# The wait for the last landing of the output moved from the end of Pool's program to the end of DVE's

## The edit

The last wait on `y_out` leaves Pool's program and is put behind the last `scale_y` in DVE's. There it is followed by an increment of the semaphore `dve_passed`, which `wait_loop` issues when `apart` is given.

```diff
             tiles, base = last_expert(dve)
             scale_y(base + tiles)
+            wait_loop(dve, y_out, 16 * (base + tiles + 1), apart=dve_passed)
 
         def dispatch(pool):
...
             tiles, base = last_expert(pool)
             store(base + tiles, 2 * (base + tiles) + 2)
-            wait_loop(pool, y_out, 16 * (base + tiles + 1))
```

## What the kernel has to compute

```python
attn_out = attn(q, k, v, n_global, n_local)        # (2, 8, 768, 64), local window and global keys
x = attn_out.transpose(0, 2, 1, 3).reshape(2, 768, 512)
u = x + ((x.transpose(0, 2, 1) @ U) @ V).transpose(0, 2, 1)
x = u + relu(u @ w_ch1) @ w_ch2
logits = x @ w_gate                                # 8 experts, one for each row
for b in range(2):
    for s in range(768):
        e = argmax(logits[b, s]) if s == 0 or local_gate[b, s] < 0.5 else prev_e
        prev_e = e
        out[b, s] = softmax(logits[b, s])[e] * (relu(x[b, s] @ w1[e]) @ w2[e])
```

## Where the time went without the edit

| | |
|---|---|
| time, median of 3 runs | 610.84 us |
| time of the profiled execution | 610.67 us |
| span of the profiled execution | 608.8 us |
| PE busy | 587.0 us (96%) |
| DVE busy | 279.0 us (46%) |
| Pool busy | 125.2 us (21%) |
| output stores (`out_dram<-ys,give`) | 15, 19.3 us on Pool |
| chain of waits | PE 80%, Pool 7%, DVE 4%, issue 3% |

### Its profile

The page is one execution under the profiler, slowest core; times in us unless marked ns, Lnnn a source line. Parts: engine busy times, 40 slices in busy tenths (PEclk is TensorE's granted clock), DMA queues, the critical chain, the costliest instruction groups (busy, mean ns, idle before and its releaser), DMA issues.

```text
span 608.8 us, 9641 instructions
## 1 busy us (share of the span) xinstructions
PE 587.0 (96%) x3282; PEld 516.9 (85%) x3283; DVE 279.0 (46%) x623; ACT 242.6 (40%) x423; POOL 125.2 (21%) x160
## 2 busy tenths in 40 slices
PE   4999999999999999999999999999999999999994
PEld 4999898988889989899989988987788788778783
DVE  6566476544421131211232357549227845784711
ACT  6988685333211111120111332332127654773521
POOL 2999991000000000000000000010312213131121
PEclk9999998999999999999999999999999999999998
DMA  8586721542001000100004151264116948494011
GB/s 320 221 311 262 292 96 38 174 137 70 0 1 53 0 1 0 53 1 0 1 26 165 70 205 37 87 211 169 62 43 212 337 142 289 148 346 167 30 41 33
DMA packets 25178, 73.87 MB, mean 121 GB/s; under 512 B 2815, under 2 KB 4367, under 8 KB 25136
## 3 DMA queue, kind: packets, MB, share of 16 engines
q1 hardware_dynamic: 22128, 65.37, 30.2%
q0 software_dynamic: 2592, 7.62, 3.7%
q10 hardware_dynamic: 416, 0.33, 0.2%
HBM read 67.02 MB, written 7.08 MB: 122 GB/s over the span
## 4 chain that ended last, share of the span: by engine, by line
PE 80%; POOL 7%; DVE 4%; issue 3%; DMA 2%; ACT 1%; SPq 1%; DVEq 1%; ACTq 0%; POOLq 0%
PE bank L506 65%; POOL k_parts L1857 3%; POOL q_parts L1854 2%; DVE wbuf L668 2%; PE bank L550 2%; PE bank L1195 2%; PE bank L1562 2%; DMA q_raw<-in_qT_dram 2%; PE bank L573 2%; POOL k_parts L1865 1%; PE bank L1574 1%; PE bank L1596 1%; PE bank L587 1%; PE bank L1595 1%; PE bank L1162 1%
## 5 line engine op out<-in xcount | busy, mean ns | idle before, releaser
L506 PE MATMUL bank<-uT,wbuf 128*128 128x384 f32 x768 | 148.6, 342 | 0.0
L506 PE MATMUL bank<-wbuf,hid 128*128 128x512 f32 x576 | 145.3, 397 | 0.0
L506 PEld LDWEIGHTS bank<-uT,wbuf 128*128 128x128 f32 x768 | 137.3, 189 | 7.8 <-issue 3.3
L506 PEld LDWEIGHTS bank<-wbuf,hid 128*128 128x128 f32 x576 | 105.6, 188 | 20.4 <-issue 0.7
L759 ACT ACTIVATE hid<-bank 128x384 fp32r<-128x384 f32 x64 | 31.5, 492 | 224.0 <-PE bank L506 224.0
L803 DVE SCALAR_TENSOR_TENSOR hid<-bank,hid 128x384 fp32r<-128x384 f32 x64 | 35.7, 558 | 174.7 <-ACT hid L759 174.7
L506 PE MATMUL bank<-wbuf,hT 128*128 128x512 f32 x360 | 90.6, 399 | 2.3 <-DVE hT L1331 2.3
L506 PE MATMUL bank<-wbuf,xT 128*128 128x512 f32 x360 | 88.8, 394 | 0.0
L506 PEld LDWEIGHTS bank<-wbuf,hT 128*128 128x128 f32 x360 | 65.2, 188 | 15.8 <-DVE wbuf L668 2.0
L506 PEld LDWEIGHTS bank<-wbuf,xT 128*128 128x128 f32 x360 | 66.3, 188 | 13.1
L1767 DVE CUSTOM_DVE_ANT_0 TS<-bank,bias 128x256 f32<-128x256 f32 (+1 forms) x96 | 34.6, 399 | 30.9 <-PE bank L1562 30.7
(11 more groups left out here) (227 smaller groups left out, 619.8 us busy)
## 6 DMA issues: line engine op xcount, KB each, us to landing
raw<-in_w_dram SPq DMA_DIRECT2D x32, 512.0 KB, 3.3
late_raw<-in_w_dram SPq DMA_DIRECT2D x32, 512.0 KB, 5.6
raw<-in_w_ch_dram SPq DMA_DIRECT2D x16, 512.0 KB, 3.9
k_raw<-in_kT_dram SPq DMA_DIRECT2D x7, 960.0 KB, 4.8
vs<-in_vw_dram SPq DMA_DIRECT2D x8, 715.0 KB, 7.6
q_raw<-in_qT_dram SPq DMA_DIRECT2D x7, 768.0 KB, 6.6
mixed<-x SPq DMA_DIRECT2D x12, 256.0 KB, 2.1
q_raw<-in_qT_dram SPq DMA_DIRECT2D x3, 256.0 KB, 4.5
```

The source lines that it names most:

```text
L506: last = pe.matmul(dst, lhs[a], rhs[b_], start=start and i == 0, stop=stop and i == 2)
```

## Timing with the edit

The kernel needs nearly the same time, 0.24% less.

| | before | after |
|---|---|---|
| time, median of 18 runs each | 610.88 us | 609.44 us |
| time of the profiled execution | 610.67 us | 608.62 us |
| span of the profiled execution | 608.8 us | 606.6 us |
| issue of the last store begins | 602.88 us | 602.29 us |
| from there to the span's end | 5.92 us | 4.31 us |

The kernel after takes 0.9976 of the time before (95% interval 0.9965 to 0.9987), 1.44 us less by the medians. The two spans differ by 2.2 us: 1.6 us behind the start of the last store's issue, where the change acts, and 0.59 us ahead of it, where both programs have the same instructions.

A forecast was written before the change was run, and what follows sets the result against it. The prediction took only the 4.9 us tail behind the last store's issue as movable, bounded by that store's landing. From 610.84 us it took off 0.4 us for a quicker ending, giving 610.4 us, range 609.0 to 611.1 us.

The forecast's parts named there:

- the tail behind the last store's issue: Kernel's end: the 4.9 us from the end of the last store's issue on Pool to the span's end; only this can move.
- The mechanism: Behind the last store: Pool ends its own program while the transfer still runs, DVE does the waiting; estimated gain 0.4 us.
- The landing: Last store's arrival, put at about 606.15 us by an earlier gather's 3.27 us; neither engine can pass the wait sooner.
- The tail behind the landing: From the landing to the span's end: at most 2.65 us for waking, ending the waiting engine's program and closing the block.
- the size of the gain: At the kernel's end: 0.66 us if Pool's 0.89 and DVE's 0.23 us reactions stand for the endings; lowered to 0.4 us.
- The rival on the faster side: Pool's program ending costs over a microsecond, hidden under the last transfer: 609.4 us or less; faster by over 0.2% had 0.28.
- one within 0.2%: Whole kernel: a time within 0.2% of the kernel before, chance 0.66.
- The way to slower: At the closing: Pool's ending waits for its DMA anyhow, DVE's reaction follows, another 0.89 us: 612.1 us; slower had 0.06.

## Looking back

### Why the prediction was right in its direction and short in its size

The main cause: Pool's closing DRAIN, the instruction with which its program ends, took 2.77 us. It stood behind the wait for the last landing and now runs beside the transfer. Putting the wait back on Pool alone, with DVE's kept, brought the stretch from the start of the last store's issue to the span's end from 4.31 back to 5.94 us and the time to 610.96 us. The sum by the rows: before, 2.7 us to the landing, 0.2 us for wake and branch, 2.77 us of DRAIN, 0.2 us of closing, 5.9 us. After, 1.02 us of issue, 3.1 us until the DRAIN is over, 0.2 us of closing, 4.3 us; the landing at 2.7 us is inside. The difference is 1.6 us in the traces and 1.44 us in the medians.

- The prediction said that only the tail behind the last store's issue can move. That held. The store also began 0.59 us earlier in the profile after, but that isn't shown to be an effect of the change: with the wait back on Pool it began at 602.36 us, near the 602.29 us of the kernel after, and without any wait at 603.15 us. The two traces show where time of this size comes from. The next rows are stretches of 1 us, with length, busy times of PE, PEld, DVE, ACT and Pool, granted clock, DMA share and GB/s; the kernel before, then the kernel after:

```profile
102.00:103.00 1.00, 0.50 (x4) 0.50 (x4) 0.45 (x1) 0.62 (x1) 0.00 (x0) 0.89 0.00 0
103.00:104.00 1.00, 1.00 (x6) 1.00 (x6) 0.00 (x0) 0.00 (x0) 0.00 (x0) 0.50 0.06 16
105.00:106.00 1.00, 1.00 (x4) 1.00 (x4) 0.33 (x3) 0.00 (x0) 0.00 (x0) 0.50 0.00 0
```

```profile
102.00:103.00 1.00, 0.38 (x4) 0.25 (x3) 0.69 (x2) 0.86 (x1) 0.00 (x0) 1.00 0.00 0
103.00:104.00 1.00, 1.00 (x10) 1.00 (x10) 0.10 (x1) 0.00 (x0) 0.00 (x0) 1.00 0.06 16
105.00:106.00 1.00, 1.00 (x7) 1.00 (x6) 0.40 (x2) 0.00 (x0) 0.00 (x0) 1.00 0.00 0
```

  In the kernel before PE ran at half its clock, 1.2 instead of 2.4 GHz, from about 103 to 106 us; in the kernel after it didn't. PE had been busy without a gap from 80 to 100 us in both, and lacked about 1.1 us of work between 100 and 105 us in both, so that gap alone doesn't tell when the clock falls. One group of four matmuls began at 98.29 us before and at 98.54 us after; a group of nine behind the slow stretch began at 113.45 and 112.78 us. The kernel after thus won 0.9 us there, in work that the change doesn't touch.
- The mechanism, that Pool ends its own program while the transfer runs and another engine waits, was right: with the wait on DVE, on ACT and on no engine the stretch was 4.31, 4.34 and 4.35 us.
- The landing was put 3.27 us behind the issue's start, after a gather that PE waited for. The store's own landing came after 2.7 us. The tail behind the landing was thus 3.2 us and not the 2.65 us that the prediction called the most.
- The step that failed is the size of the gain. It was taken from the engines' reactions in mid-stream, 0.89 us on Pool less 0.23 us on DVE, and the 0.66 us were cut to 0.4 us. These are times to react to a semaphore and to begin the next work; ending a program is another thing. Pool's ending measured 2.77 us as one DRAIN, against 17 ns on DVE behind its wait. Of it 1.6 us ended up hidden, about the 1.7 us between the end of the store's issue and the landing.
- The rival on the faster side, an ending of Pool's program of more than a microsecond that hides under the transfer, is what happened. It was priced at 609.4 us or less and the kernel took 609.44 us, but the nearness is luck: an ending of just over a microsecond gives 609.8 us, and no row stood behind the difference. With 0.28 the faster outcome was held for less likely than one within 0.2%, which had 0.66. The rows that settle it were in the trace before: the sequencers' rows of the block's closing, which busy times and the timeline leave out.
- The way to slower, Pool's ending waiting for its DMA anyhow with DVE's reaction behind it, did not come. With a memset of 1.00 us behind the store Pool's DRAIN ended 2.1 us behind the landing instead of 1.4 us, and in the kernel after DVE was done 1.3 us ahead of Pool.

The Trainium skill, VectorE: DVE Perf Modes, section The DRAIN you can't avoid, tells of DRAINs of the preamble and postamble that the runtime adds, about 12 ns, constant, on all five engines. The DRAINs of this trace stand on lines of the program itself, so they need not be the same. Those at the start on DVE, ACT, SP and TensorE (7 to 10 ns) and DVE's behind its wait (17 ns) are about as short. Pool's are not, with 194 ns at the start and 2772 ns at the end, nor are those that stand behind work still running, 139 ns on ACT, 764 ns on DVE and 2702 ns on TensorE.

### What to carry to other kernels

Look at the sequencers' rows of the program's closing before judging a change at its end, and ask for each engine what it still has to do once the last wait is passed. Ask too whether its DRAIN only spans work that is still running, as PE's 2702 ns did, or comes on top of it, as Pool's did. Where Pool has issued work and then waits last, give the wait to an engine whose closing is short, or let Pool drain ahead of the wait: the first brought the stretch from the start of the last store's issue to the end from 5.92 to 4.31 us, the second to 4.70 us. Such a gain is bounded by the transfer that hides it, and moving the wait has no more to give here: Pool's DRAIN now ends last, and taking the wait out altogether won nothing more. Whether a drain ahead of the last store, in the 4.9 us for which Pool is idle before it, would make the closing one shorter was not tried.

### What the runs showed of the hardware

- Idle time doesn't pay Pool's DRAIN. Before, Pool's last issue had ended at 603.90 us, the landing was at 605.6 us, and the DRAIN that began at 605.8 us still took 2.77 us; with a memset of 1.00 or 1.43 us ahead of it, it ended 2.78 us behind the memset. It seems to be work that starts only when the DRAIN runs.
- It is paid once. A second DRAIN on Pool, behind the first and a passed wait on a semaphore, took 47 ns. Pool's DRAIN at the start of the program, behind small memsets and with no indirect DMA yet, took 194 ns. Whether the 2.8 us come from indirect DMAs, of which Pool had issued 32 here (15 stores and 17 gathers), from their number, or from Pool's long program as such, was not tried and stays open.
- Pool's DRAIN ends at no fixed time behind the DMA's landing: 1.4 us behind it in the kernel after, 2.1 and 2.5 us with the two memsets, and 3.0 us in the kernel before, where it stood behind the wait. It ended 2.78 us behind each memset and 3.1 us behind the end of the store's row.
- The DRAINs of the other engines end with the work in front of them. DVE's closing DRAIN was over 0.08 us behind its last instruction and ACT's 0.04 us; PE's 2.70 us end with its last matmul.
